# The sums of x's blocks for the next pass: on GpSimd, in a row, instead of on VectorE

## The chip, the cores and the metric

One core of a Trainium2 chip runs the whole program. The metric is the device time of one execution in microseconds (us); the number shown is the median of three runs. A profiled execution gives the trace from which every row below is taken.

## The reference

Masked attention and then two layers of the same form. All of it is float32.

```python
scores = scale * q @ k.T                                # batch 4, heads 8, 576 rows, head size 64
scores = where(scores >= max(scores) - tau, scores, -1e9)
x = softmax(scores) @ v                                 # then 2304 tokens x 512
h = x @ w_in;  x = (h - tanh(h)) @ w_out                # 512 -> 2048 -> 512
h = x @ w_in2; x = (h * sigmoid(h)) @ w_out2            # 512 -> 2048 -> 512
```

## The kernel before

The program has an attention part (to about 306 us of the span) and two layers behind it. The layers are cut into `PASSES` = 6 passes: 3 for the first layer, each on a third of the tokens (768, as two halves of `TW` = 384), and 3 for the second.

Each of the two products of a layer is done on 2x2 blocks with seven products of sums of blocks instead of eight products of blocks (the seven products are numbered 1 to 7). So a pass needs sums: of x's blocks (products 4, 3, 1, 6 and 7 need one; 2 and 5 take a block as it is), of the weights' blocks, and of the blocks of g, the values behind the nonlinearity. Every operand is split into a rounded high part and a low part, the difference; one product is three matmuls (low by high, high by low, high by high). The high part is a ScalarE copy, the low part a VectorE subtraction.

A pass `z` has two stages. The hidden stage (`hidden(z)` on ScalarE and VectorE, `product_of` on TensorE, line 1314) runs over `FP` = 8 blocks of the hidden width and fills four kinds of results, `c11`, `c12`, `c21`, `c22`. The projection (`project(z)`, line 1390 on TensorE) runs over `BATCHES` = 28 batches of 12 matmuls: seven products in the order 5, 4, 3, 1, 2, 7, 6, four batches each. Batch 0 of a projection is done ahead of the last two products (6 and 7) of the hidden stage; batches 1 to 27 follow.

The order of the work on each engine is written out by hand, and each engine runs its own list in that order. In step `i` of a projection VectorE does, one after another, the sum of g's blocks for batch `i + 3` (`g_sum_of`, line 1107, only for products 4, 3, 1, 7 and 6, so not for batches 0 to 3 and 16 to 19), and the low part for batch `i + 2` (`g_lo_of`, line 1121). Behind them in some steps stand the sums of x's blocks for the next pass (`x_sum_of`, line 1049) and the low parts of x (`x_lo_of`, lines 1057 and 1061):

```python
X_SUM_AT = {2: (4,), 3: (3,), 6: (1,), 9: (6,), 11: (7,)}
X_HI_AT = {6: (5, 4), 9: (2, 3), 12: (1,), 14: (6,), 15: (7,)}
X_LO_AT = {13: (5, 4), 14: (2, 3), 15: (1,), 16: (6,), 26: (7,)}
```

ScalarE makes the high part of g for batch `i + 3` (line 847) and by `X_HI_AT` those of x (lines 800, 803). There are four buffers for g's operands: `g_sum_of` for a batch waits until the batch four before it is done, `g_hi_of` likewise. A batch on TensorE waits for `g_split`, which the low part of that batch increments.

The sum of a block pair of x is written over the place of the low operand of x (`x_sum` and `x_op` start at the same address), so no sum may be formed before the last product of x of the running pass, number 7 of its last block, is through: `m7_done`.

GpSimd does the sums of the weights' blocks: per block of the hidden width `w_sums_a` (lines 588, 589) and `w_sums_b` (lines 595, 596), two blocks ahead. The last pair of a pass waits in `w_sums_b` for the same count of `m7_done`. In passes 0 to 2 it also sums weights of the second layer (`next_sums_of`, line 603). Through a projection it has nothing to do. The five sums of x for pass 0 are done by GpSimd already, in the attention part (`x_sums_of`, line 578).

SP (the SyncE queue) issues the loads of the weights; none of them waits for the sums of x.

Of the kernel before, what the change touches and what calls it, by code (L numbers as in the profile page):

```python
# [64 lines left out]
SPLITS = 3  # L65
PASSES = LAYERS * SPLITS
TW = TOKENS // SPLITS // 2
WIDE = 2 * TW
FP = DF // P // 2
# [4 lines left out]
X_SLOT = {2: 0, 5: 1, 1: 2, 3: 3, 4: 4, 6: 5, 7: 6}  # L74
# [124 lines left out]
def tile_views(dst, bank, j):  # L199

    if j < 2 * FULL:
# [6 lines left out]
X_SUMMED = (4, 3, 1, 6, 7)  # L208
X_SUMS = {1: (0, 0, 1, 1, ALU.add), 3: (0, 1, 1, 1, ALU.subtract), 4: (1, 0, 0, 0, ALU.subtract),
          6: (0, 0, 0, 1, ALU.add), 7: (1, 0, 1, 1, ALU.add)}  # L210
# [3 lines left out]
STAGE_AT = [next(g for g in range(2, PAIRS * BATCH) if TILES * g + 4 >= POOL_STEPS[PIECES * f + PIECES - 1] or g == PAIRS * BATCH - 1)  # L214
            for f in range(FP)]
TAIL_SUMS = {STEPS: (4,), STEPS + 2: (3,), STEPS + 4: (1,), STEPS + 6: (6,), STEPS + 8: (7,)}
X_SUM_AT = {2: (4,), 3: (3,), 6: (1,), 9: (6,), 11: (7,)}
X_HI_AT = {6: (5, 4), 9: (2, 3), 12: (1,), 14: (6,), 15: (7,)}
X_LO_AT = {13: (5, 4), 14: (2, 3), 15: (1,), 16: (6,), 26: (7,)}

# [1 line left out]
def build(nc, q_in, k_in, v_in, tau_in, w_in, scr, out):  # L222
    ctx = ExitStack()
    with ctx:  # L224
# [3 lines left out]
        def sem(name):  # L228
            return ctx.enter_context(nc.semaphore(name))
# [23 lines left out]
        def over(*shapes):  # L253
            with ExitStack() as stack:
                return [stack.enter_context(nc.sbuf_tensor(n, s, dt)) for n, s, dt in shapes]
# [24 lines left out]
        x_sum, = over(("x_sum", [P, 2, 7, WIDE], F32))  # L280
# [20 lines left out]
        def x_block(z, k, t):  # L301

            at = z % SPLITS * WIDE + t * TW
            return xT[:, 2 * k:2 * k + 2, at:at + TW]

        def y_tile(z, n, t):
            at = z % SPLITS * WIDE + t * TW
            return xT[:, n, at:at + TW]
# [55 lines left out]
        x_sums = sem("x_sums")  # L364
# [8 lines left out]
        m7_done = sem("m7_done")  # L373
# [14 lines left out]
        y_by_act = sem("y_by_act")  # L388
        p_diff_done = sem("p_diff_done")
        y22_done = sem("y22_done")  # L390
# [153 lines left out]
        def _(pool):  # L544
# [24 lines left out]
                    pool.tensor_tensor(op[:, s, 1], sums[:, s, 1], op[:, s, 0].bitcast(F32),  # L569
                                       ALU.subtract).then_inc(stage_lo, 1)  # L570

            def x_sums_of(product):
                k0, t0, k1, t1, how = X_SUMS[product]
                if product == X_SUMMED[0]:
                    pool.wait_ge(qk_split, 4 * (PAIRS * BATCH - 1))
                    pool.wait_ge(out_taken, 16)
                    pool.wait_ge(scores_done, TILES * (PAIRS * BATCH - 1))
                pool.tensor_tensor(x_sum[:, 0, X_SLOT[product]].rearrange("p (k t) -> p k t", k=2), x_block(0, k0, t0),
                                   x_block(0, k1, t1), how).then_inc(x_sums, 1)

            def w_sums_a(u):
                raw, sums = w_raw[u % 2], w_sum[u % 2]
                pool.wait_ge(w_loaded[u % 2], 16 * (u // 2 + 1))
                if u < 2:
                    pool.wait_ge(stage_stored, 16 * FP)
                else:
                    pool.wait_ge(m1_done, u - 1)
                pool.tensor_tensor(sums[:, 2, 1], raw[:, 0], raw[:, 3], ALU.add).then_inc(w_sums, 1)  # L588
                pool.tensor_tensor(sums[:, 3:5, 1], raw[:, 0:4:2], raw[:, 1:4:2], ALU.add).then_inc(w_sums, 1)  # L589

            def w_sums_b(u):
                raw, sums = w_raw[u % 2], w_sum[u % 2]
                if u >= 2:
                    pool.wait_ge(m7_done, u - 1)
                pool.tensor_tensor(sums[:, 5, 1], raw[:, 2], raw[:, 0], ALU.subtract).then_inc(w_sums, 1)  # L595
                pool.tensor_tensor(sums[:, 6, 1], raw[:, 1], raw[:, 3], ALU.subtract).then_inc(w_sums, 1)

            def next_sums_of(f):
                pool.wait_ge(next_loaded, 16 * (f + 1))
                if f > 0:  # L600
                    pool.wait_ge(next_stored, 16 * f)
                for i, (a, b, how) in enumerate(W_SUMS):
                    pool.tensor_tensor(stage[:, 2 + i, 1].bitcast(F32), stage_raw[:, a], stage_raw[:, b],
                                       how).then_inc(next_sums, 1)
# [61 lines left out]
            for z in range(PASSES):  # L666
                nexts = NEXT[z] if z < len(NEXT) else ()
                for j in range(FP):
                    u = FP * z + j + 2
                    if u < JOBS:  # L670
                        w_sums_a(u)
                    if j % 2 == 0 and j // 2 < len(nexts):
                        next_sums_of(nexts[j // 2])
                    if u < JOBS:
                        w_sums_b(u)

        @block.scalar
        def _(act):
# [249 lines left out]
        def _(dve):  # L928
# [110 lines left out]
                    dve.tensor_tensor(stage[:, s, 1], stage[:, s, 1].bitcast(F32), stage[:, s, 0].bitcast(F32),  # L1039
                                      ALU.subtract).then_inc(next_lo, 1)  # L1040

            def x_sum_of(z, product):
                k0, t0, k1, t1, how = X_SUMS[product]
                if product == X_SUMMED[0]:
                    dve.wait_ge(m7_done, FP * z)
                    if z >= SPLITS:
                        dve.wait_ge(y_by_act, 6 * (z - SPLITS + 1))
                        dve.wait_ge(y22_done, 2 * (z - SPLITS + 1))
                dve.tensor_tensor(x_sum[:, 0, X_SLOT[product]].rearrange("p (k t) -> p k t", k=2), x_block(z, k0, t0),
                                  x_block(z, k1, t1), how).then_inc(x_sums, 1)  # L1050

            def x_lo_of(z, product):
                slot = X_SLOT[product]
                dve.wait_ge(x_hi, 7 * z + X_ORDER.index(product) + 1)
                if product in X_SUMMED:
                    dve.wait_ge(x_sums, 5 * z + X_SUMMED.index(product) + 1)
                    dve.tensor_tensor(x_op[:, 0, slot], x_sum[:, 0, slot], x_op[:, 1, slot].bitcast(F32),
                                      ALU.subtract).then_inc(x_split, 1)
                else:
                    b = {2: 0, 5: 1}[product]  # L1060
                    dve.tensor_tensor(x_op[:, 0, slot].rearrange("p (k t) -> p k t", k=2), x_block(z, b, b),
                                      x_op[:, 1, slot].bitcast(F32).rearrange("p (k t) -> p k t", k=2),
                                      ALU.subtract).then_inc(x_split, 1)
# [36 lines left out]
            def g_sum_of(gb):  # L1100
                z, product, q = g_index(gb)
                if product not in SUMMED:
                    return
                a, b, how = G_SUMS[product]
                dve.wait_ge(batch_done, gb - G_SLOTS + 1)
                dve.wait_ge(c_done, 4 * FP * (z + 1))
                dve.tensor_tensor(g_sum[gb % G_SLOTS][:, 1], c_tile(a, z, 2 * q, 2), c_tile(b, z, 2 * q, 2),  # L1107
                                  how).then_inc(g_sums, 1)
# [45 lines left out]
            def project(z):  # L1154
                for i in range(BATCHES):
                    if i + 3 < BATCHES:
                        g_sum_of(BATCHES * z + i + 3)
                    if i + 2 < BATCHES:
                        g_lo_of(BATCHES * z + i + 2)
                    if i == 8:  # L1160
                        dve.wait_ge(batch_done, BATCHES * z + 8)
                        dve.wait_ge(c_done, 4 * FP * (z + 1))
                        for n, taken in enumerate((t5, c21_copy)):
                            dve.wait_ge(p_t5_taken, 2 * z + n + 1)
                            dve.tensor_tensor(bank[n]["11"], bank[n]["21"], taken[:],
                                              ALU.subtract).then_inc(p_seed11_done, 1)
                    if i == 23:
                        for n in range(2):
                            dve.wait_ge(y_by_act, 6 * z + 3 + n)
                            dve.tensor_tensor(y_tile(z, 2 + n, 1), y_tile(z, n, 1), y_tile(z, 2 + n, 0),  # L1170
                                              ALU.subtract).then_inc(p_diff_done, 1)
                    if z + 1 < PASSES:
                        for product in X_SUM_AT.get(i, ()):
                            x_sum_of(z + 1, product)
                        for product in X_LO_AT.get(i, ()):
                            x_lo_of(z + 1, product)
                dve.wait_ge(batch_done, BATCHES * (z + 1))
                for n in range(2):
                    dve.wait_ge(p_diff_done, 2 * z + n + 1)
                    dve.tensor_tensor(y_tile(z, 2 + n, 1), bank[n]["22"], y_tile(z, 2 + n, 1),  # L1180
                                      ALU.add).then_inc(y22_done, 1)
# [16 lines left out]
            for z in range(PASSES):  # L1198
                hidden(z)
                project(z)  # L1200
# [269 lines left out]
```

## Time and profile before

| | |
|---|---|
| median of 3 runs | 1135.16 us (1131.64 to 1136.63) |
| the profiled execution | 1134.14 us |
| its span | 1132.3 us |
| TensorE matmul busy | 1033.3 us, 91% |
| VectorE busy | 874.7 us, 77% |
| ScalarE busy | 688.2 us, 61% |
| GpSimd busy | 489.0 us, 43% |
| mean granted clock of TensorE | 0.964 |

In the profile PE is TensorE, PEld its weight load, DVE VectorE, ACT ScalarE, POOL GpSimd, SP SyncE. The time of the execution is somewhat longer than its span, which goes from the first to the last instruction. A busy share is an average over stages; the stages of this kernel differ. Matmuls are pipelined, so a busy PE is not PE at its peak. The granted clock is a share of full speed.

### The profile page before, as it was taken

How to read it: one execution, taken by the hardware profiler on the slowest of the kernel's cores; microseconds unless marked ns; L12 is line 12 of the kernel's file. 1: busy time of each engine (PE TensorE's matmuls, PEld its weight loads, DVE VectorE, ACT ScalarE, POOL GpSimd, SP SyncE). 2: the span in 40 equal slices, each digit the busy share in tenths (PEclk: the TensorE clock that was granted, in tenths of full speed). 3: DMA queues.
4: the chain of work that ended last, by engine and by line, in shares of the span. 5: the costliest groups of instructions: out<-in, count | busy, mean ns of one | idle time of the engine just before them, and what ended most of it. 6: DMA issues, size and time to landing. Idle time of an engine off the chain costs nothing. (4 is left out here: it accounts for less than half of the span.)

```text
span 1132.3 us, 18009 instructions
## 1 busy us (share of the span) xinstructions
PE 1033.3 (91%) x6004; PEld 932.4 (82%) x6004; DVE 874.7 (77%) x1678; ACT 688.2 (61%) x1346; POOL 489.0 (43%) x522
## 2 busy tenths in 40 slices
PE   4899999999887889986799888999999999999998
PEld 3667676666576879976799788999999998999898
DVE  6899998899756789566897778965699458955486
ACT  5899998998745455345463555636655465536443
POOL 6999998996844420245300453004500352005100
PEclk9999999999988899998999899999999999999999
DMA  7145345423216457254484542834267434834076
GB/s 269 57 178 191 138 168 184 148 71 117 65 47 230 159 185 257 86 214 143 139 267 159 192 142 94 266 125 149 76 215 230 154 106 136 260 127 168 19 249 216
DMA packets 57883, 181.00 MB, mean 160 GB/s; under 512 B 5056, under 2 KB 6592, under 8 KB 57792
## 3 DMA queue, kind: packets, MB, share of 16 engines
q1 hardware_dynamic: 57504, 179.78, 46.7%
q8 instruction: 49, 0.80, 0.3%
q14 instruction: 42, 0.34, 0.1%
q10 hardware_dynamic: 288, 0.07, 0.0%
HBM read 145.75 MB, written 34.08 MB: 159 GB/s over the span
## 5 line engine op out<-in xcount | busy, mean ns | idle before, releaser
L1314 PE MATMUL b<-x_op,w_op 128*128 128x384 f32 x2016 | 380.2, 350 | 45.2 <-DVE b L1073 32.9
L1314 PEld LDWEIGHTS b<-x_op,w_op 128*128 128x128 f32 x2016 | 371.0, 199 | 52.8 <-DVE b L1073 36.5
L1390 PE MATMUL b<-g_op,w 128*128 128x384 f32 x2016 | 362.0, 340 | 23.1 <-DVE g_op L1121 14.8
L1390 PEld LDWEIGHTS b<-g_op,w 128*128 128x128 f32 x2016 | 355.6, 191 | 29.2 <-issue 18.9
L588 POOL TENSOR_TENSOR w_sum<-w_raw 128x256 f32<-128x256 f32 x48 | 37.0, 771 | 395.9 <-PE b L1314 395.9
L847 ACT ACTIVATE g_op<-g_sum 128x768 fp32r<-128x768 f32 x120 | 101.7, 848 | 139.4 <-DVE g_sum L1107 129.3
L967 DVE TENSOR_SCALAR_CACHE_REDUCE probs<-scores,fine 128x576 f32<-128x576 f32 x144 | 116.9, 812 | 15.7 <-PE scores L1275 15.3
L1275 PEld LDWEIGHTS scores<-k_lo,q_parts 128*128 128x128 f32 x336 | 64.7, 195 | 71.2 <-issue 40.1
L1275 PE MATMUL scores<-k_lo,q_parts 128*128 128x288 f32 x336 | 107.4, 343 | 17.3 <-DVE q_parts L1011 7.3
L999 DVE SCALAR_TENSOR_TENSOR probs<-scores,stats,probs 128x576 f32<-128x576 f32 x144 | 117.8, 818 | 0.1
L620 POOL TENSOR_SCALAR probs<-probs,rinv 128x576 f32<-128x576 f32 x144 | 108.8, 756 | 20.0 <-DVE rinv L992 13.3
L1121 DVE TENSOR_TENSOR g_op<-g_sum,g_op 128x768 fp32r<-128x768 f32 x120 | 114.2, 952 | 1.3
L731 ACT ACTIVATE probs<-probs,stats 128x576 f32<-128x576 f32 x144 | 111.3, 773 | 1.2 <-DVE probs L999 0.8
L1297 PE MATMUL tps<-ident,probs 128*128 128x128 f32 x656 | 98.5, 279 | 2.4 <-POOL probs L620 1.7
L717 ACT ACTIVATE pT<-tps 128x512 f32<-128x512 f32 x144 | 85.7, 595 | 23.8 <-PE tps L1297 23.2
L1238 PE MATMUL pv<-pT,v_all 128*64 128x288 f32 x512 | 91.8, 441 | 7.6 <-ACT xT L706 4.9
L830 ACT ACTIVATE h_act<-b 128x384 f32<-128x384 f32 x96 | 45.8, 488 | 83.6 <-DVE diff L1080 51.4
L1275 PE MATMUL scores<-k_hi,q_parts 128*128 128x288 f32 x336 | 93.9, 302 | 0.0
L1297 PEld LDWEIGHTS tps<-ident,probs 128*128 128x128 f32 x656 | 79.5, 143 | 5.2 <-POOL probs L620 2.8
L595 POOL TENSOR_TENSOR w_sum<-w_raw 128x256 f32<-128x256 f32 x48 | 46.2, 962 | 86.4 <-PE b L1314 86.4
L589 POOL TENSOR_TENSOR w_sum<-w_raw 128x512 f32<-128x512 f32 x48 | 71.8, 1496 | 0.0
L1107 DVE TENSOR_TENSOR g_sum<-c 128x768 f32<-128x768 f32 x72 | 68.6, 952 | 2.8 <-PE b L1390 2.5
(84 smaller groups left out, 1345.7 us busy)
## 6 DMA issues: line engine op xcount, KB each, us to landing
w<-scr SPq DMA_DIRECT2D x168, 512.0 KB, 4.4
w_raw<-w_in SPq DMA_DIRECT2D x56, 512.0 KB, 3.4
scr<-w_op SPq DMA_DIRECT2D x8, 1792.0 KB, 8.4
scr<-stage SPq DMA_DIRECT2D x8, 1792.0 KB, 7.0
k_raw<-k_in SPq DMA_DIRECT2D x15, 576.0 KB, 5.7
q_raw<-q_in SPq DMA_DIRECT2D x15, 576.0 KB, 7.0
v_all<-v_in SPq DMA_DIRECT2D x16, 320.0 KB, 3.1
stage_raw<-w_in SPq DMA_DIRECT2D x8, 512.0 KB, 7.9
```

Source lines behind the costliest of these rows:

```text
L620: pool.tensor_scalar(tile, tile, r, 1.0, ALU.mult, ALU.mult).then_inc(norm_done, 1)
L717: last = act.activation(dst, src, ACT.Copy)
L731: act.activation(tile, tile, ACT.Exp, bias=stats[:, c, 0:1], scale=-SCALE / FINE, accum_out=rowsum[:, c:c + 1]).then_inc(exp_done, 1)
L847: act.activation(g_op[gb % G_SLOTS][:, 0], source, ACT.Copy).then_inc(g_hi, 1)
L967: dve.tensor_scalar(tile, scores[q % SBUFS][:, :, 0:HALF], fine[:], None, ALU.mult, ALU.max, accum_out=finemax[:, c:c + 1]).then_inc(max_d ...
L999: dve.scalar_tensor_tensor(out=tile, in0=scores[q % SBUFS][:, :, 0:HALF], scalar=stats[:, c, 1:2], in1=tile, op0=ALU.is_lt, op1=ALU.subtra ...
L1121: dve.tensor_tensor(g_op[slot][:, 1], source, g_op[slot][:, 0].bitcast(F32), ALU.subtract).then_inc(g_split, 1)
L1238: last = pe.matmul(pv[h * DH:(h + 1) * DH, 0:HALF], v_of(u, c, h), keys[c][h], start=(c == 0), stop=(c == FULL))
L1275: last = pe.matmul(scores[q % SBUFS][:, a, c0:c0 + w], rows, keys, start=(i == 0), stop=(i == len(todo) - 1))
L1297: last = pe.matmul(bank[:, c, :], block, ident[:], is_transpose=True, start=True, stop=True)
L1314: last = pe.matmul(out, a, b, start=fresh and k == 0 and i == 0, stop=k == 1 and i == 2, skip_group_check=True)
L1390: last = pe.matmul(bank[n][kind], x, y, start=fresh and q == 0 and f == 0 and i == 0, stop=q == 3 and f == 1 and i == 2, skip_group_check= ...
```

## The change

`x_sum_of` leaves VectorE's list, and with it the table `X_SUM_AT`. GpSimd's `x_sums_of` takes a pass, has the waits of the removed function for passes behind the first, and is called for all five products at the end of each pass but the last, behind the last `w_sums_b`.

```diff
-X_SUM_AT = {2: (4,), 3: (3,), 6: (1,), 9: (6,), 11: (7,)}
...
-            def x_sums_of(product):
+            def x_sums_of(product, z=0):
                 k0, t0, k1, t1, how = X_SUMS[product]
-                if product == X_SUMMED[0]:
+                if product == X_SUMMED[0] and z == 0:
                     pool.wait_ge(qk_split, 4 * (PAIRS * BATCH - 1))
                     pool.wait_ge(out_taken, 16)
                     pool.wait_ge(scores_done, TILES * (PAIRS * BATCH - 1))
-                pool.tensor_tensor(x_sum[:, 0, X_SLOT[product]].rearrange("p (k t) -> p k t", k=2), x_block(0, k0, t0),
-                                   x_block(0, k1, t1), how).then_inc(x_sums, 1)
+                if product == X_SUMMED[0] and z > 0:
+                    pool.wait_ge(m7_done, FP * z)
+                    if z >= SPLITS:
+                        pool.wait_ge(y_by_act, 6 * (z - SPLITS + 1))
+                        pool.wait_ge(y22_done, 2 * (z - SPLITS + 1))
+                pool.tensor_tensor(x_sum[:, 0, X_SLOT[product]].rearrange("p (k t) -> p k t", k=2), x_block(z, k0, t0),
+                                   x_block(z, k1, t1), how).then_inc(x_sums, 1)
...
                     if u < JOBS:
                         w_sums_b(u)
+                if z + 1 < PASSES:
+                    for product in X_SUMMED:
+                        x_sums_of(product, z + 1)
...
-            def x_sum_of(z, product):
...
                     if z + 1 < PASSES:
-                        for product in X_SUM_AT.get(i, ()):
-                            x_sum_of(z + 1, product)
                         for product in X_LO_AT.get(i, ()):
                             x_lo_of(z + 1, product)
```

## Rows read from the trace of the kernel before

**Rows 1.** The page's chain that ended last: shares of the span by engine.
```profile
PE 37%; DVE 1%; ACT 1%; issue 1%; DVEq 0%; ACTq 0%
```

**Rows 2.** Busy time by stretch (start:end, length, busy per engine, clock, DMA), two projections.
```profile
410.50:467.60 57.10, 57.03 (x325) 56.23 (x326) 52.93 (x62) 29.19 (x42) 0.45 (x1) 1.00 0.65 212
824.30:882.30 58.00, 58.00 (x326) 58.00 (x327) 52.66 (x63) 29.24 (x42) 0.00 (x0) 0.97 0.64 209
```

**Rows 3.** Waits: engine and line, what for, us in total, times, longest.
```profile
PE b L1390 <- DVE g_op L1121: 14.8, 6, 2.5
```

**Rows 4.** Timeline (start, length, engine, line), start of pass 0's projection.
```profile
408.01 0.95 DVE L1025 TENSOR_TENSOR w_op<-w_sum,w_op 128x768 fp32r<-128x768 f32 x1
408.10 1.44 POOL L595 TENSOR_TENSOR w_sum<-w_raw 128x256 f32<-128x256 f32 x1 [4.86 <-PE b L1314]
409.34 1.02 DVE L1121 TENSOR_TENSOR g_op<-c,g_op 128x768 fp32r<-128x768 f32 x1
409.34 2.42 DVE L1121 TENSOR_TENSOR g_op<-c,g_op 128x768 fp32r<-128x768 f32 x2
409.51 1.44 POOL L596 TENSOR_TENSOR w_sum<-w_raw 128x256 f32<-128x256 f32 x1
410.51 49.68 PE L1390 MATMUL b<-g_op,w 128*128 128x384 f32 x281 [2.49 <-DVE g_op L1121]
411.69 0.95 DVE L1107 TENSOR_TENSOR g_sum<-xT,c 128x768 f32<-128x768 f32 x1
412.56 0.94 DVE L1121 TENSOR_TENSOR g_op<-c,g_op 128x768 fp32r<-128x768 f32 x1
413.43 0.95 DVE L1107 TENSOR_TENSOR g_sum<-xT,c 128x768 f32<-128x768 f32 x1
415.17 0.95 DVE L1049 TENSOR_TENSOR x_sum<-xT 128x768 f32<-128x768 f32 x1
```

**Rows 5.** Timeline, start of pass 3's projection.
```profile
822.61 0.72 POOL L596 TENSOR_TENSOR w_sum<-w_raw 128x256 f32<-128x256 f32 x1
823.14 1.88 DVE L1121 TENSOR_TENSOR g_op<-c,g_op 128x768 fp32r<-128x768 f32 x2 [1.55 <-ACT g_op L847]
824.30 57.97 PE L1390 MATMUL b<-g_op,w 128*128 128x384 f32 x324 [2.45 <-DVE g_op L1121]
827.54 0.96 DVE L1107 TENSOR_TENSOR g_sum<-xT,c 128x768 f32<-128x768 f32 x1 [0.78 <-PE b L1390]
```

**Rows 6.** Timeline, places where GpSimd and VectorE meet, and one where they don't.
```profile
299.89 1.83 POOL L578 TENSOR_TENSOR x_sum<-xT 128x768 f32<-128x768 f32 x1
300.93 1.60 DVE L1061 TENSOR_TENSOR x_op<-xT,x_op 128x768 fp32r<-128x768 f32 x1 [1.17 <-ACT x_op L803]
...
385.45 1.26 POOL L589 TENSOR_TENSOR w_sum<-w_raw 128x512 f32<-128x512 f32 x1
385.51 1.76 DVE L1030 TENSOR_TENSOR w_op<-w_sum,w_op 128x512 fp32r<-128x512 f32 x1 [5.50 <-ACT w_op L779]
386.68 1.17 POOL L595 TENSOR_TENSOR w_sum<-w_raw 128x256 f32<-128x256 f32 x1
...
817.88 0.69 DVE L1030 TENSOR_TENSOR w_op<-w_sum,w_op 128x512 fp32r<-128x512 f32 x1
```

**Rows 7.** Stretches, TensorE alone: length, busy (matmuls), granted clock, DMA.
```profile
388.00:390.00 2.00, 2.00 (x7) 0.50 0.05 6
...
824.30:825.70 1.40, 1.40 (x8) 0.91 0.00 0
825.70:829.10 3.40, 3.40 (x13) 0.54 0.17 36
829.10:882.20 53.10, 53.10 (x308) 1.00 0.69 226
```

**Rows 8.** Lines of the x sums: count, ns min/median/max, first and last start.
```profile
L1049 DVE TENSOR_TENSOR x_sum<-xT x25: 946/950/955, 415.2 to 973.0; 128x768 f32<-128x768 f32 x25
L578 POOL TENSOR_TENSOR x_sum<-xT x5: 1827/1833/1841, 284.2 to 299.9; 128x768 f32<-128x768 f32 x5
```

More of the change, by code:

```diff
@@ L1040, in next_lo_of @@
                                       ALU.subtract).then_inc(next_lo, 1)
-            def x_sum_of(z, product):
[L1043 to L1050, printed above, removed]
             def x_lo_of(z, product):
```

## The prediction

> **What bounds the kernel now.** I read the chain that ended last first. It holds TensorE for 37% of the span against 1% for VectorE and 1% for ScalarE [rows 1]: apart from the short idle spells below, TensorE sets the end. Then I took the projections one by one in the table by stretches. In 57.1 us of pass 0's projection TensorE is busy 57.03, VectorE 52.93, ScalarE 29.19 and GpSimd 0.45 [rows 2]. So the change takes work from an engine that is nearly full and gives it to an empty one, which looks like a gain. But TensorE does not wait for VectorE inside the projection: its waits on the low parts of g (line 1121) are 14.8 us in 6 cases, longest 2.5 [rows 3], which is one per pass, ahead of the second batch. After it the matmuls run through: 324 of them in 57.97 us in pass 3 [rows 5]. A shorter VectorE queue therefore buys next to nothing. What counts is whether VectorE becomes late.
>
> Its margin is read from the timeline of pass 0 [rows 4]. TensorE starts batch 1 at 410.51 and takes about 2.09 us a batch at full clock (pass 3: 57.97 less the 1.7 us of its slow stretch, below, over 27 batches), so it wants batch 2 at 412.60, batch 3 at 414.69, batch 4 at 416.78, batch 5 at 418.87. VectorE ends the low part of batch 2 at 411.76 (409.34 + 2.42) and that of batch 3 at 413.50 (412.56 + 0.94). Margins are about 1 us; a single GpSimd sum of 1.83 us doesn't fit into one.
>
> **What is removed.** Per pass from the first to the fifth, five sums of 128x768 on VectorE: 25 of 950 ns [rows 8]. Back to back, an operation of this size follows the last after 0.87 us (411.69, 412.56, 413.43) [rows 4], so VectorE is relieved of 4.35 us a pass, 0.87 each in steps 2, 3, 6, 9 and 11. By itself this is worth 0 us: TensorE covers it. At most it removes the small slips by which a projection of passes 0 to 2 (57.1 us with no slow stretch) is longer than 27 times 2.09 = 56.4: 0.7 us x 3 = 2.
>
> **What is added.** Five sums on GpSimd, all to one line of code that the trace shows five times at a median of 1833 ns [rows 8]. They stand behind the pass's last pair of w sums, which waits for the same product 7; no later work is queued behind them but the next pass's w sums, which come after the projection's 57 us, and SP's queue isn't touched. In GpSimd's own time they cost nothing. The x high parts on ScalarE first want a sum in step 6, and x's operand space is free by then, as now.
>
> **What they do to VectorE** is the price. The rows show that an operation of VectorE with both inputs in SBUF and a GpSimd sum don't run together [rows 6]. GpSimd's x sum runs from 299.89 to 301.72; VectorE's operation of 950 ns, issued at 300.93, takes 1.60: it began effectively at 301.58, 0.14 before the visible end of the sum. A 512 sum at 385.45 (1.26) stretches the VectorE operation at 385.51 from 0.69 to 1.76. The other way about, the 256 sum at 408.10 takes 1.44 instead of 0.72 behind VectorE's operation at 408.01. And when both have a queue they take turns: after the sum at 385.45 the waiting VectorE operation goes next and GpSimd's sum at 386.68, already issued, waits (1.17 for 0.72); at 409.34 to 411.76 two VectorE operations take 2.42 in place of 1.8, with the sum of 409.51 let in between [rows 4]. So a turn of GpSimd costs VectorE 1.83 - 0.13 = 1.70 us, and a turn of VectorE lasts 0.95 - 0.14 = 0.81. All g sums and g low parts of the first steps have both inputs in SBUF, and they stand in a row.
>
> Pass 0, by these turns, in place of what [rows 4] show. GpSimd's last w sum ends at 410.95, and VectorE's low part of batch 2 holds until 411.63. Then: sum 1 to 413.33, g sum 4 to 414.14, sum 2 to 415.84, low part 3 to 416.65, sum 3 to 418.35, g sum 5 to 419.16, sum 4 to 420.86, low part 4 to 421.67, sum 5 to 423.37, and now VectorE is alone: g sum 6, low part 5 ending at 425.19, g sum 7, low part 6 ending at 426.93. TensorE takes up an operand 0.15 after its end (that of batch 1 ends at 409.34 + 1.02 = 410.36, the matmuls start at 410.51). Batch 3 starts at 416.93 in place of 414.69, batch 4 at 421.95 in place of 416.78, batch 5 at 425.34 in place of 418.87, batch 6 at 427.43 with its operand ready: 6.5 us late. From there VectorE needs 1.74 a batch against 2.09 and no longer has x sums, so it gets ahead again; but TensorE has no idle time to win the 6.5 back from. Passes 1 and 2 have the same order of instructions: 3 x 6.5 = 19.5.
>
> Pass 3 starts otherwise [rows 5]: the last w sum ends at 823.33, while VectorE's low part 1 (823.14) holds until 823.95; and TensorE's clock is low for 3.4 us from 825.70 (batch 2 starts about 827.4, batch 3 about 830.2, each a step before the release of a g sum, as at 827.54). Turns: sum 1 to 825.65, low part 2 to 826.46, sum 2 to 828.16, g sum 4 to 828.97, sum 3 to 830.67, low part 3 ending 831.61, sum 4 to 833.18, g sum 5, sum 5 to 835.69, low part 4 ending 836.64. Batch 3 starts at 831.76 for 830.2, batch 4 at 836.79 for 832.3, batch 5 follows without a wait: 4.5 us late. Passes 3 and 4: 9.0. The last pass has no sums. Together 28.5.
>
> The Trainium skill (SBUF — State Buffer, "A bandwidth-pool intuition that's wrong") describes the same exclusive lock, but has the blocked side start some 115 ns after the holder's end; in this trace it starts about 0.13 before the visible end. By the page a turn of both would be about 3.0 us instead of 2.5, VectorE's delay 2 us a pass longer, and the sum near 39. The measurement decides.
>
> **The clock.** TensorE idles before batch 1 of every pass for about 2.5 us, and in pass 3 the granted clock falls to 1.2 GHz behind it for 3.4 us (0.54 in the row, against 1.00 before and after) [rows 7]; in pass 0 it doesn't. A low stretch costs half its length, 1.7 us, unless TensorE would be waiting then anyway. After a longer idle, at 384 to 388, it was low for longer: 7 matmuls in the 2 us from 388, where 308 in 53.1 us, or 11.6 in 2, is the rate at full clock [rows 7]. The new gaps (2.2, 2.9 and 1.3 us within 11 us) are as long as the ones that brought it on. Bounds: 0, and two stretches of 1.7 in each of five passes, 17. Half of a stretch's cost falls into new waits, so I take one whole stretch in three of five passes: 5.
>
> **The sum.** 28.5 + 5 - 0.5 (slips gone) = 33. The profiled execution took 1134.1 us around its span of 1132.3; the median shown is 1135.2. 1135.2 + 33 = 1168.
>
> **Rivals.**
> Longer blocks (chance 0.15). GpSimd keeps the turn for all five sums, or the clock stays low for two stretches. One block of 8.5 us puts batch 3 of pass 0 at 422.1 (7.4 late) and batch 2 of pass 3 at 833.6 (5.3 late on batch 3): 33 us, and idles of 5 to 7 us with lower clock behind them, 12 more: 1180. For it: 384 to 392. Against: the turns at 385 and 409.
> GpSimd gives way (0.09). VectorE's unbroken row goes first and the sums wait for a gap; ScalarE then waits for sum 4 in step 6 and the others in turn, VectorE runs dry behind it and so lets one in at a time. Each costs at most 1.8 less 1 of margin: between 0 and 20 in all, about 1145. Against: no row shows GpSimd passed over twice.
> The other side: relief (0.06). VectorE and GpSimd hardly meet, because the five sums end before VectorE is pressed or because the lock is not taken for operands laid out as these. Then margins grow by up to 4.35 us a pass, the slips go and TensorE's clock is steadier: 2 to 3 us, 1132. It decides if the sum on GpSimd leaves VectorE's spacing at 0.87. The Trainium skill (Perfetto Trace Analysis, "Optimizing Scalar/DVE Operations") also allows that offloading from a full VectorE may make sense, and names the shared port as the doubt. For it: 52.93 of 57.1 busy. Against: the operation at 300.93 met this very sum.
> That the change doesn't do what it says is not likely: the waits of the new sums are met when they come up.
>
> **Numbers.** Forecast with alternate turns 0.70, its own range 1154 to 1180. With the rivals, the range 1150 to 1186 leaves out relief, most of the second rival and a tail. The measurement tells 0.5% (5.7 us) from no change: faster 0.04, within 0.07, slower 0.89, the two small ones from relief and from the cheap end of the second rival.
>
> **What would show it.** Five GpSimd sums of 128x768 from about 411 us on, each 2.5 us instead of 1.83, some 12 us in a row; in that stretch VectorE's g sums and low parts at about 2.6 each; TensorE's waits on line 1121 rising from 14.8 us in 6 cases to over 40 in some 19; no x sums on VectorE; afterwards VectorE idle on TensorE. The forecast fails if those VectorE operations keep 0.95, if TensorE has no wait between batches 2 and 5, or if the projections keep 57 us.

## The result and the profile after

The changed kernel took 1159.69 us (median of 4, 1157.89 to 1167.09) against 1135.25 before: ratio 1.0227, 95% interval 1.0181 to 1.0273, 24.4 us slower. On the chip of the first experiments it took 1161.74 against 1133.81 (1.0260, 1.0221 to 1.0300), 27.9 us. The profiled execution is the longest of its four: 1167.09 around a span of 1164.5, so 33.0 over the profiled execution of before. I forecast 1168 us, 33 more, with a range from 1150 to 1186.

First the waits of TensorE in the changed kernel (line 1385 is the projection's matmul, 1118 the low part of g).

```profile
PE b L1385 <- DVE g_op L1118: 37.6, 18, 2.7
```

It answers to [rows 3]: 22.8 us more, in 18 waits instead of 6. Where they lie is seen at the start of pass 0's projection: the timeline of VectorE (lines 1104, g sums, and 1118), GpSimd (582, x sums) and TensorE, as start, length, engine and line.

```profile
410.42 2.42 DVE L1118 TENSOR_TENSOR g_op<-c,g_op 128x768 fp32r<-128x768 f32 x2
410.59 1.44 POOL L600 TENSOR_TENSOR w_sum<-w_raw 128x256 f32<-128x256 f32 x1
411.59 4.40 PE L1385 MATMUL b<-g_op,w 128*128 128x384 f32 x24 [2.49 <-DVE g_op L1118]
411.99 12.54 POOL L582 TENSOR_TENSOR x_sum<-xT 128x768 f32<-128x768 f32 x5
412.77 2.58 DVE L1104 TENSOR_TENSOR g_sum<-xT,c 128x768 f32<-128x768 f32 x1
415.28 2.57 DVE L1118 TENSOR_TENSOR g_op<-c,g_op 128x768 fp32r<-128x768 f32 x1
...
417.78 2.58 DVE L1104 TENSOR_TENSOR g_sum<-xT,c 128x768 f32<-128x768 f32 x1
418.00 2.35 PE L1385 MATMUL b<-g_op,w 128*128 128x384 f32 x12 [2.01 <-DVE g_op L1118]
420.28 2.56 DVE L1118 TENSOR_TENSOR g_op<-g_sum,g_op 128x768 fp32r<-128x768 f32 x1
...
422.76 2.59 DVE L1104 TENSOR_TENSOR g_sum<-xT,c 128x768 f32<-128x768 f32 x1
422.99 3.04 PE L1385 MATMUL b<-g_op,w 128*128 128x384 f32 x12 [2.64 <-DVE g_op L1118]
425.27 0.95 DVE L1118 TENSOR_TENSOR g_op<-g_sum,g_op 128x768 fp32r<-128x768 f32 x1
```

The reader is to see three things. GpSimd's five sums take 12.54 us, 2.51 each, where one alone takes 1.83 [rows 8]. In that stretch each VectorE operation is 2.56 to 2.59 long and starts 2.5 us after the last; with GpSimd done, the one of 425.27 is 0.95 again. And TensorE starts batches 3 and 4 just behind the low parts at 418 and 423. Against [rows 4], where its matmuls run on from 410.51, there is a wait in front of each.

Then the stretches, each from batch 1 to the end of a projection, passes 0 to 5 of the changed kernel, and the same of before.

```profile
411.60:475.00 63.40, 58.41 (x325) 57.36 (x326) 57.52 (x57) 29.16 (x42) 12.93 (x6) 0.97 0.61 191
566.00:629.00 63.00, 58.36 (x325) 57.60 (x326) 57.41 (x57) 29.15 (x42) 12.91 (x6) 0.97 0.61 193
712.40:775.60 63.20, 58.52 (x325) 57.53 (x326) 57.47 (x57) 29.21 (x42) 12.98 (x6) 0.97 0.61 191
842.70:908.00 65.30, 60.89 (x325) 59.83 (x326) 57.16 (x57) 29.16 (x42) 11.51 (x5) 0.92 0.60 186
973.50:1036.00 62.50, 58.33 (x324) 57.75 (x325) 56.88 (x57) 29.21 (x42) 11.51 (x5) 0.97 0.62 194
...
sum 375.40, PE 352.47 PEld 347.77 DVE 330.06 ACT 170.38 POOL 61.85; mean PE 58.74 PEld 57.96 DVE 55.01 ACT 28.40 POOL 10.31
```

```profile
410.50:467.50 57.00, 56.93 (x325) 56.13 (x326) 52.93 (x62) 29.19 (x42) 0.45 (x1) 1.00 0.66 212
...
824.30:882.10 57.80, 57.80 (x324) 57.80 (x325) 52.66 (x62) 29.24 (x42) 0.00 (x0) 0.97 0.65 210
...
sum 344.80, PE 344.46 PEld 341.85 DVE 307.60 ACT 170.55 POOL 1.38; mean PE 57.41 PEld 56.98 DVE 51.27 ACT 28.42 POOL 0.23
```

The projections together are 30.6 us longer (375.4 against 344.8). TensorE's busy time in them rose by 8.0 (352.5 against 344.5), its idle time by 22.6, which are the waits above. The busy part is not all clock. A batch that stands between two waits shows as 2.35 us, one inside a run as 2.09, and there are twelve more breaks: about 3.1 us by my estimate. The other 4.9 are slow matmuls, less the small slips that are gone: passes 0 to 2 had a granted clock of 1.00 and have 0.97, pass 3 had 0.97 and has 0.92, pass 4 has 0.97 in both. By starts of batch 1 and of the matmuls behind the projection, passes 0 to 4 are 6.4, 6.1, 6.2, 7.5 and 4.7 us longer. VectorE's busy time grew by 22.5 us though it has 25 operations fewer: a blocked operation counts as busy. The last pass, which has no sums, is as before. Outside the projections the two profiles differ by 32.2 - 30.6 = 1.6 us.

### The profile page after: what moved, and what is told of

It is laid out like the page before. It is cut to its first block and busy times, and to the rows that moved or that the text cites. A ratio compares the mean times of both kernels' runs of the same rounds, so it can differ in the third digit from the quotient of the medians.

```text
span 1164.5 us, 18009 instructions
## 1 busy us (share of the span) xinstructions
PE 1042.1 (89%) x6004; PEld 938.8 (81%) x6004; DVE 897.0 (77%) x1653; ACT 688.4 (59%) x1346; POOL 551.9 (47%) x547
## 5 line engine op out<-in xcount | busy, mean ns | idle before, releaser
L1309 PEld LDWEIGHTS b<-x_op,w_op 128*128 128x128 f32 x2016 | 370.6, 198 | 53.7 <-DVE b L1070 37.4
L1385 PE MATMUL b<-g_op,w 128*128 128x384 f32 x2016 | 371.8, 345 | 45.8 <-DVE g_op L1118 37.6
L1385 PEld LDWEIGHTS b<-g_op,w 128*128 128x128 f32 x2016 | 363.4, 195 | 54.0 <-issue 43.8
L974 DVE TENSOR_SCALAR_CACHE_REDUCE probs<-scores,fine 128x576 f32<-128x576 f32 x144 | 116.8, 811 | 14.8 <-PE scores L1270 14.2
L1118 DVE TENSOR_TENSOR g_op<-g_sum,g_op 128x768 fp32r<-128x768 f32 x120 | 122.1, 1018 | 1.3
L724 ACT ACTIVATE pT<-tps 128x512 f32<-128x512 f32 x144 | 85.7, 595 | 22.8 <-PE tps L1292 22.2
L1104 DVE TENSOR_TENSOR g_sum<-xT,c 128x768 f32<-128x768 f32 x48 | 67.0, 1395 | 7.8 <-PE b L1385 7.6
```

The source lines that it names most:

```text
L974: dve.tensor_scalar(tile, scores[q % SBUFS][:, :, 0:HALF], fine[:], None, ALU.mult, ALU.max, accum_out=finemax[:, c:c + 1]).then_inc(max_d ...
L1118: dve.tensor_tensor(g_op[slot][:, 1], source, g_op[slot][:, 0].bitcast(F32), ALU.subtract).then_inc(g_split, 1)
L1309: last = pe.matmul(out, a, b, start=fresh and k == 0 and i == 0, stop=k == 1 and i == 2, skip_group_check=True)
L1385: last = pe.matmul(bank[n][kind], x, y, start=fresh and q == 0 and f == 0 and i == 0, stop=q == 3 and f == 1 and i == 2, skip_group_check= ...
```

## The experiments

They were timed in three groups, each on one chip beside the kernel before: the first four (the kernel before took 1133.81 us there), the next four (1134.13) and the last two (1133.43). Between groups the ratios to the kernel before are to be compared.

**The changed kernel again.**

> The changed kernel again, as the measure for the others on this chip. It should repeat 1158 to 1161 us, some 24 us over the kernel before.

1161.74 us (1160.16 to 1162.86), a little over the expected. Its waits on the low part of g were 37.4 us in 17, and batches 1, 3 and 4 of pass 0 began at 408.50, 414.92 and 419.91: the same 6.4 and 11.4 us apart.

**Useless sums on GpSimd in the kernel before.** One part of the change alone: the load on GpSimd, at its place, with VectorE's list untouched.

```diff
...
+                if z + 1 < PASSES:
+                    pool.wait_ge(m7_done, FP * (z + 1))
+                    for n, product in enumerate(X_SUMMED):
...
+                        ones = ident[:].unsqueeze(1).broadcast_to((P, 6, P))
+                        pool.tensor_tensor(spare[:].rearrange("p (k t) -> p k t", k=6), ones, ones,
+                                           how).then_inc(spare_done, 1)
```

> The kernel before, with VectorE's sums of x kept, and beside them five GpSimd additions of 768 columns on constants into spare memory, in the place where the change has its sums. They are waste; the output is not touched. Theory (turns for the shared read path of VectorE and GpSimd): all of the loss is there, and more than in the changed kernel, since VectorE isn't relieved of its own sums: two of them (0.87 each) fall into the stretch that is late, the others into steps with little margin. So some 2 us a pass more than the changed kernel, 1165 to 1175. Rival (the loss comes from where the sums of x are formed, or who waits for them): no loss, 1135. Rival (one long block): as the theory, but VectorE would have one wait of 8.5 us instead of five of 1.6.

1161.73 us, ratio 1.0258 (1.0219 to 1.0297): all of the loss is there without moving a single sum of x. Which engine forms the sums of x, and who waits for them, is therefore not the cause. The size was missed; I expected 3 to 13 us more than the changed kernel, and it came out level. The timeline shows one reason: these additions, which read the same 128 columns again and again, come round sooner.

```profile
408.20 10.74 POOL L685 TENSOR_TENSOR spare<-ident 128x768 f32<-128x768 f32 x5
408.98 2.22 DVE L1118 TENSOR_TENSOR g_sum<-xT,c 128x768 f32<-128x768 f32 x1
411.12 2.22 DVE L1132 TENSOR_TENSOR g_op<-c,g_op 128x768 fp32r<-128x768 f32 x1
...
417.53 2.22 DVE L1060 TENSOR_TENSOR x_sum<-xT 128x768 f32<-128x768 f32 x1
```

A pair of turns is 2.15 us instead of 2.51, five are 1.8 us shorter a pass, and that is about what VectorE's kept sums cost (two of 0.87 in the late stretch). There is a second difference: the granted clock in the projections of passes 0 to 2 is 1.00 here, behind waits of 1.28 to 1.93 us, and 0.97 in the changed kernel. So the two times agree because several small differences cancel; the turns are shown by the timeline and not by the equal total.

**No sums at all: the relief alone.**

```diff
-                if z + 1 < PASSES:
-                    for product in X_SUMMED:
-                        x_sums_of(product, z + 1)
...
+                if product in X_SUMMED and z > 0:
+                    k0, t0 = X_SUMS[product][0:2]
+                    act.activation(x_op[:, 1, slot].rearrange("p (k t) -> p k t", k=2), x_block(z, k0, t0),
+                                   ACT.Copy).then_inc(x_hi, 1)
...
```

> The changed kernel without the five GpSimd sums of passes 1 to 5; x's first block stands in for each sum, so the values of these passes are not the reference's. This is the relief of VectorE alone. Theory: TensorE was not waiting for VectorE behind batch 1, so 4.35 us a pass less on VectorE buy 0 to 2 us in all: 1132 to 1136, projections of passes 0 to 2 at 56.4 to 57.1 us. Rival (VectorE, nearly full, was the bound of the projections): 10 to 20 us faster, 1115 to 1125.

1129.74 us (1125.47 to 1133.94), ratio 0.9984 (0.9960 to 1.0009): no measurable gain from 4.35 us a pass less on VectorE. (The low part on VectorE reads the same stand-in as the high part.) TensorE's waits on the low part of g are what they were [rows 3]. The stretch of pass 0 is 56.3 us instead of 57.0, that of pass 3 still 57.8:

```profile
PE b L1391 <- DVE g_op L1124: 14.8, 6, 2.5
...
408.90:465.20 56.30, 56.28 (x325) 56.30 (x326) 49.68 (x57) 29.31 (x42) 0.46 (x1) 1.00 0.65 215
...
819.20:877.00 57.80, 57.80 (x325) 57.80 (x326) 49.28 (x57) 29.19 (x42) 0.00 (x0) 0.97 0.65 210
```

Three times some 0.7 us is the whole relief in the projections. VectorE was busy for 93% of a projection and still not its bound. The spans differ by 5.1 us (1127.2 against 1132.3); 1.6 of that lies ahead of the first projection (batch 1 at 408.9 against 410.5), where the change has not touched anything yet.

**GpSimd busy, but reading nothing.**

```diff
-                    for product in X_SUMMED:
-                        x_sums_of(product, z + 1)
+                    pool.wait_ge(m7_done, FP * (z + 1))
+                    for n in range(12):
...
+                        pool.memset(spare[:], 0.0).then_inc(spare_done, 1)
```

> As the kernel without the five sums, but GpSimd is busy in their place for some 12 us a pass with 12 fills of spare memory (1344 columns each), which write and read nothing. Theory (what the two engines take turns for is reading): VectorE's g sums and low parts keep 0.95 us, no time lost, within 3 us of the kernel without the sums. Rival (any GpSimd instruction beside VectorE, or its writes, hold VectorE up, or the clock falls because GpSimd is busy): VectorE's operations of the first steps at 2 us or more, 1150 to 1165.

1129.06 us (1127.27 to 1130.32), ratio 0.9959 (0.9941 to 0.9978), level with the kernel without sums. The gain of 2 to 7 us over the kernel before is clear of the noise here, and more than the 2 us seen in the projections; in both profiles part of it lies ahead of the first projection. In the same stretch as before, GpSimd's fills (line 687) run through and VectorE's operations stay at 0.95:

```profile
408.94 13.24 PE L1399 MATMUL b<-g_op,w 128*128 128x384 f32 x75 [2.49 <-DVE g_op L1132]
409.32 12.75 POOL L687 MEMSET spare<- 128x1344 f32 x10
410.12 0.95 DVE L1118 TENSOR_TENSOR g_sum<-xT,c 128x768 f32<-128x768 f32 x1
410.98 0.94 DVE L1132 TENSOR_TENSOR g_op<-c,g_op 128x768 fp32r<-128x768 f32 x1
411.85 0.95 DVE L1118 TENSOR_TENSOR g_sum<-xT,c 128x768 f32<-128x768 f32 x1
```

So it isn't GpSimd's being busy, nor its writes, that hold VectorE up. What the sums do and the fills don't is read two operands and add them; which of the two counts, these runs don't separate. The Trainium skill (SBUF — State Buffer, "Who interferes with whom") puts it down to the reading: a VectorE instruction with two SBUF inputs contends with a GpSimd instruction that reads SBUF, not with one that only writes. By that rule, the trace agrees, with 2.58 us beside sums and 0.95 beside fills.

**Each sum in two halves.**

```diff
...
+                for k in range(2):
+                    last = pool.tensor_tensor(to[:, k], x_block(z, k0, t0)[:, k], x_block(z, k1, t1)[:, k], how)
+                last.then_inc(x_sums, 1)
```

> The changed kernel with each GpSimd sum cut in two of 384 columns (10 a pass). Theory (strict turns, one instruction each): a turn of GpSimd now holds about 0.85 us instead of 1.70, and ten VectorE operations are hit instead of five, each stretched from 0.95 to some 1.75; batches 3 to 7 take about 3.3 us each instead of two at 5. TensorE is late by 5 x (3.3 - 2.09) less 1.2 of margin, about 5 us a pass instead of 6: 1152 to 1160. Rival (GpSimd keeps the path while it has work): waits of VectorE unchanged in size, five times 1.6 or one long one, 1160.

1150.62 us (1146.83 to 1154.24), ratio 1.0131 (1.0091 to 1.0172), just below the expected range. The turns are as expected: ten VectorE operations of 1.75 to 1.77, one GpSimd instruction between each two, and TensorE waiting a little in front of every batch from 3 to 7.

```profile
410.28 4.43 PE L1390 MATMUL b<-g_op,w 128*128 128x384 f32 x24 [2.49 <-DVE g_op L1123]
410.69 16.88 POOL L587 TENSOR_TENSOR x_sum<-xT 128x384 f32<-128x384 f32 x10
411.46 1.77 DVE L1109 TENSOR_TENSOR g_sum<-xT,c 128x768 f32<-128x768 f32 x1
...
415.07 2.35 PE L1390 MATMUL b<-g_op,w 128*128 128x384 f32 x12 [0.36 <-DVE g_op L1123]
...
418.43 2.32 PE L1390 MATMUL b<-g_op,w 128*128 128x384 f32 x12 [1.02 <-DVE g_op L1123]
```

GpSimd needs longer for the same sums (16.88 us for 12.54), yet the kernel is faster, and the projection of pass 0 is 5.0 us longer than before instead of 6.4: VectorE gets one operation through per GpSimd instruction, with instructions of 384 columns as with those of 768. The rival in which GpSimd keeps the path while it has work is out.

**The sums spread over the projection.**

```diff
                 if z + 1 < PASSES:
                     for product in X_SUMMED:
+                        pool.wait_ge(batch_done, BATCHES * z + {4: 4, 3: 7, 1: 9, 6: 12, 7: 13}[product])
                         x_sums_of(product, z + 1)
```

> The changed kernel with GpSimd's sums no longer in a row: they wait until batches 4, 7, 9, 12 and 13 of the projection are done. Theory: the same five turns of 1.70 us, but with VectorE, freed of its own sums, up to 1 to 3 us ahead when each comes. Between batches 4 and 15 VectorE has 0.35 us a batch to spare, 4.2 in all, and the turns want 8.5, so about 2 to 3 us a pass are still lost: 1140 to 1152. It can't beat the kernel before by more than its slips. Rival (only the bunching hurts): 1133 to 1136.

1153.30 us (1151.14 to 1156.95), ratio 1.0169 (1.0138 to 1.0201), a little above my range and far from the rival's 1133 to 1136. TensorE runs without a wait to batch 9, and then loses after all:

```profile
408.69 19.39 PE L1386 MATMUL b<-g_op,w 128*128 128x384 f32 x108 [2.49 <-DVE g_op L1119]
...
429.12 2.35 PE L1386 MATMUL b<-g_op,w 128*128 128x384 f32 x12 [1.04 <-DVE g_op L1119]
...
443.78 2.35 PE L1386 MATMUL b<-g_op,w 128*128 128x384 f32 x12 [1.32 <-DVE g_op L1119]
```

From 408.69 to the next pass's matmuls at 469.52 it is 60.8 us, 3.9 more than before, where I had 2 to 3; the other four passes lose 3.9 to 5.4. The waits are still 30.3 us in 24. Bunching is only a part of the price: each spread sum still stretches one VectorE operation from 0.95 to 2.6 us, and by batches 10 and 16 VectorE has used up what it was ahead.

**Batches 1 and 2 made ready early,** in the kernel before. The rows had shown that TensorE waits for VectorE only there [rows 3].

```diff
+                    if j == FP - 1:
+                        for i in range(1, 3):
+                            g_hi_of(BATCHES * z + i)
                     nonlinear("22", u)
                     nonlinear("11", u)
...
+                    if j == FP - 1:
+                        g_lo_of(BATCHES * z + 1)
+                        g_lo_of(BATCHES * z + 2)
                     gate("22", u)
...
-                    if i + 2 < BATCHES:
+                    if 0 < i and i + 2 < BATCHES:
```

> The kernel before, with the high and low parts of g for batches 1 and 2 made earlier: on ScalarE and VectorE ahead of the last block's nonlinearities and gates instead of behind them. Nothing about x is changed. If TensorE's time in a projection is set by when its next operand is ready, the one wait of a pass (14.8 us in 6) goes: up to 2.4 us a pass, 13 in all, and the low clock behind it in passes 3 to 5 may go too (1.7 each): 1117 to 1124. Rival (another wait takes its place, on a weight block or on batch 3): 1130 to 1135.

1118.01 us (1116.36 to 1118.56), ratio 0.9853 (0.9828 to 0.9877). The waits on the low part of g fell from 14.8 us in 6 to these:

```profile
PE b L1393 <- DVE g_op L1122: 4.3, 14, 0.6
```

and the projections of passes 3 to 5 have no low clock any more (granted clock 1.00 for 0.97). This version beats both kernels.

**The same edit on the changed kernel.**

> The same edit on the changed kernel. Theory (turns): GpSimd's sums start as early as before the edit, bound to the same product, and VectorE's next operations end where they ended, so TensorE starts batches 1 and 2 earlier and then waits longer for batch 3. VectorE only has one or two operations fewer inside the row of turns, and is up to 3.5 us earlier by that. So less is gained than in the kernel before, 3 to 9 us: 1150 to 1157, and the distance between the two kernels grows from 24 to 30 or more. Rival (the loss is a fixed cost on its own): the same gain as in the kernel before, distance 24.

1148.28 us (1147.58 to 1157.17), ratio 1.0140 (1.0096 to 1.0184): 11 to 13 us less than the changed kernel (timed on other chips), more than the 3 to 9 expected, and 30 over the kernel with the same edit and VectorE's own sums. In the timeline batch 1 starts at 403.04, and the row of turns takes TensorE back:

```profile
403.04 4.33 PE L1388 MATMUL b<-g_op,w 128*128 128x384 f32 x24
...
405.41 12.53 POOL L582 TENSOR_TENSOR x_sum<-xT 128x768 f32<-128x768 f32 x5
...
408.92 2.35 PE L1388 MATMUL b<-g_op,w 128*128 128x384 f32 x12 [1.55 <-DVE g_op L1119]
...
413.90 3.87 PE L1388 MATMUL b<-g_op,w 128*128 128x384 f32 x12 [2.64 <-DVE g_op L1119]
```

**One sum on GpSimd where VectorE is idle.** The kernel with early batches 1 and 2, with product 7's sum on GpSimd behind batch 25 and its high part in step 26; the other four stay on VectorE.

```diff
-X_SUM_AT = {2: (4,), 3: (3,), 6: (1,), 9: (6,), 11: (7,)}
-X_HI_AT = {6: (5, 4), 9: (2, 3), 12: (1,), 14: (6,), 15: (7,)}
+X_SUM_AT = {2: (4,), 3: (3,), 6: (1,), 9: (6,)}
+X_HI_AT = {6: (5, 4), 9: (2, 3), 12: (1,), 14: (6,), 26: (7,)}
...
+                    pool.wait_ge(batch_done, BATCHES * z + 25)
...
```

Its neighbour, measured again, and this one:

> The kernel with batches 1 and 2 of g made early, again with more rounds, as the measure for the next one: 1116 to 1119 us.

> The same kernel, with one of the five sums of x (product 7) on GpSimd, at the place where VectorE has next to nothing left: after batch 25 of the projection, with its high part moved to step 26 of ScalarE. The other four stay on VectorE. Theory (a GpSimd sum costs what it holds from VectorE, less what VectorE has to spare there): the turn of 1.70 us falls into some 4 us in which VectorE waits for TensorE, so it costs nothing, and 0.87 us are saved at step 11, where margins are thin: 0 to 2 us faster than its neighbour, 1115 to 1118. Rival (a GpSimd sum in a projection costs about 1 us wherever it is, as in the row of five): 5 us slower, 1122. Rival (moving the last operand of x to the end makes the next pass wait): 1125 or more, with waits of TensorE on the low parts of x.

1116.36 us (1113.99 to 1117.97) and 1117.10 us (1113.95 to 1118.59), ratios 0.9849 (0.9818 to 0.9879) and 0.9858 (0.9830 to 0.9885): no difference. The sum is held up and holds up VectorE there too, but nobody waits for it:

```profile
456.29 3.47 DVE L1132 TENSOR_TENSOR g_op<-g_sum,g_op 128x768 fp32r<-128x768 f32 x2
456.95 2.01 POOL L684 TENSOR_TENSOR x_sum<-xT 128x768 f32<-128x768 f32 x1 [49.23 <-PE b L1403]
...
463.14 1.02 DVE L1193 TENSOR_TENSOR xT<-b,xT 128x384 f32<-128x384 f32 x2 [2.32 <-PE b L1403]
```

Two low parts take 3.47 us, where the same two take 2.0 without a sum. Behind them VectorE still waits 2.32 us for TensorE. A fixed price of 1 us per sum (1122) is out, and so is a wait of the next pass for this operand (1125 or more): TensorE has no wait on the low parts of x. The hoped-for gain at step 11 is not there either.

## Why the prediction was right

**What bounds the kernel.** That TensorE doesn't wait for VectorE behind batch 1, and that relief is therefore worth 0 to 2 us: the kernel without the sums gives 0.7 us in each of passes 0 to 2 and nothing in 3 and 4. Its median is 4.1 us lower all the same; what lies outside the projections was not forecast.

**The turns.** The cycle was put at 1.70 + 0.81 = 2.51 us; five GpSimd sums take 12.54. The batches of pass 0 were forecast at 6.42, 11.44 and 14.83 us behind batch 1 for batches 3, 4 and 5. The changed kernel has 6.41 (418.00), 11.40 (422.99) and, with a wait of 0.34 at 426.37, 14.78. In pass 3, forecast 7.46 and 12.49, it has 7.51 and 12.51 (batches 3 and 4 at 850.18 and 855.18, batch 1 at 842.67). All of it came from the few places in the kernel before where the two engines meet by chance [rows 4 and 6].

The Trainium skill (SBUF — State Buffer, "A bandwidth-pool intuition that's wrong") has 115 ns behind the holder's end, for descriptors that GpSimd writes behind a VectorE copy. Carried over to these turns it would have made the cycle about 3.0, an estimate; the trace has 2.51. My sum for that case, near 39, left out the 5 of the clock: 28.5 and 5 times 2 are 38.5, and with clock and slips it is 43.

**The sum.** The forecast was 28.5 us of lateness, 5 for the clock and 0.5 of slips back, 33. In the profile the projections are 30.6 longer. The turns came as forecast; the term of the clock was too large. In passes 0 to 2 the clock was low for 3.4 us from early in batch 4 (3.04 us in pass 0 instead of 2.35), but that took the place of a wait: batch 5 waited 0.34 in pass 0 instead of 1.3, and not at all in passes 1 and 2. So these passes are 6.4, 6.1 and 6.2 longer, where the turns alone were put at 6.5. In pass 3 the clock was low from 851.0 to 861.1, some 10 us where I counted with 3.4, and that pass is 7.5 longer instead of 4.5. Pass 4, with its one low stretch as before, is 4.7 longer. The clock's net price is thus about 3 us, all in one pass, and not one stretch of 1.7 in each of three. In the profile of the repeated kernel it is pass 4 that has the long low stretch and pass 3 that hasn't, at the same 30.7 us in all. Why it comes in one of the two is open.

Against the timed medians the forecast is 5 to 9 us too high (24.4 and 27.9 measured). That it meets the profiled execution at 33.0 is luck in part, since this is the longest of the four. In the profile of the repeated kernel the span is 28.8 longer, 1.9 less than its projections: 2.0 are gained ahead of the first one (batch 1 at 408.50 against 410.51) and 1.9 in the hidden stage behind it, and 2.0 lost in later ones. Ahead of the first projection nothing was changed, and yet the profiles have batch 1 between 407.8 and 411.6 where batches 1 and 2 aren't made early. For an execution near the median of 1159.69 there is no profile, so it is open where the 6 us between its 24.4 and the 30.6 of the projections are won back.

**The signs named ahead** were there but for one size: waits of 37.6 us in 18 cases, where I wrote over 40 in some 19.

**The rivals.** A block of all five sums fell with the timeline and the halves. The other half of that rival, a clock that stays low for longer than one stretch, did come true, in one pass of five. GpSimd giving way fell too: it was passed over once per turn, never twice. Relief is 2 us in the projections. A price for the load itself or for GpSimd's writes, which the prediction didn't list, fell with the fills.

## What to carry to other kernels

Before work goes from VectorE to GpSimd, look what VectorE runs at that moment: if its operations have two SBUF inputs and the GpSimd work reads SBUF, each GpSimd instruction delays one VectorE operation by nearly its own length (1.64 us here, a spacing of 2.51 for 0.87, where the move saves 0.87), and a row of them delays as many in a row. A nearly full engine is only worth relieving if another one waits for it: count the waits first, place by place; here the six that existed, with the low clock behind three of them, were worth 16 to 17 us by an edit that moved no work to another engine. Where a move must be made, one instruction of 768 columns in a stretch in which VectorE idles cost nothing here, and in a row ten short instructions cost less than five long ones.

## What the runs showed of the hardware

GpSimd's fills of 1344 columns (1.22 us each) ran beside two-input VectorE operations without either being stretched. A pair of turns took 2.15 us with GpSimd additions that read the same 128 columns six times, and 2.51 with ones that read 768 different columns; the additions also differ in taking one tile for both inputs, so which property shortens the turn is not shown.

In passes 0 to 2, waits of 2.0 and 2.6 us with 2.35 us of matmuls between them stood ahead of 3.4 us at 1.2 GHz (granted clock 0.97 for 1.00 over 63 us). The wait of 2.5 us before batch 1 in the same passes had no low clock behind it, nor had the waits of 1.28, 1.93 and 1.5 us in the kernel with useless sums (1.00 over 63 us). In pass 3, waits of 2.45, 0.19 and 2.67 us stood ahead of some 10 us at 1.2 GHz.
